# Moving work within a fixed schedule: key terms after the first probabilities, expert activations ahead of the block's last rows

## The diff under test

It has two groups of edits. In the attention, VectorE computes the probabilities of step 0 right after the scan for the second chunk; the second chunk's key terms, TensorE's transpose of them, and the copy to their place come later, inside step 0. In the blocks, TensorE's order at the start of a block is changed, ScalarE and VectorE take the first activations ahead of the rest of a block's x, and the loops over the experts of these two engines are written out.

```diff
@@ TensorE, step(n)
+                if n == 0:
+                    pe.wait_ge(ucol_first, 1)
+                    turn_early_terms(1)
                 if more:
                     turn_outputs(n)
@@ TensorE, mlp_block(t)
                     mlp_own(t, 0)
+                    mlp_own(t, 1)
                     first_downs(t - 1, FT - 2)
-                    mlp_own(t, 1)
+                    other_halves(mlp_pair(t, 0))
                     last_downs(t - 1)
-                    other_halves(mlp_pair(t, 0))
                     other_halves(mlp_pair(t, 1))
@@ TensorE, expert_block(e, t): blocks after the first
                     expert_own(e, t, 0)
                     expert_down(*before, 3, LOW_FIRST, 8)
+                    other_halves(expert_pair(e, t, 0))
                     expert_own(e, t, 1)
                 else:
...
                     last_downs(NBLK - 1)
-                other_halves(expert_pair(e, t, 0))
-                other_halves(expert_pair(e, t, 1))
-                if n == 0:
+                    other_halves(expert_pair(e, t, 0))
+                    other_halves(expert_pair(e, t, 1))
                     pe.wait_ge(x2_read, NBLK)
                 expert_down(e, t, 0, LOW_FIRST, 1)
+                if n > 0:
+                    other_halves(expert_pair(e, t, 1))
                 expert_own(e, t, 2)
@@ TensorE, before the steps
-            pe.wait_ge(ucol_first, 1)
-            turn_early_terms(1)
@@ ScalarE
             with act.Fori(1, NBLK) as t:
-                block_outputs(t - 1)
                 copy_a(t, 0, False)
+                block_rest(t - 1)
+                block_high(t - 1)
                 copy_a(t, 1, False)
...
-            block_outputs(NBLK - 1)
+            block_rest(NBLK - 1)
+            block_high(NBLK - 1)
+            for f in range(2):
+                expert_high(0, f)
             rest_outputs(NBLK - 1)
             act.wait_ge(x2_ready, NBLK)
-            with act.Fori(0, E) as e:
...
+            for f in range(2, EFT):
+                expert_high(0, f)
+            for n in range(1, E * NBLK):
+                for f in range(EFT):
+                    expert_high(n, f)
@@ VectorE, attention
             then(nc.vector.tensor_tensor_scan(e_cb[:, 0, 1:P], ...))
-            then(nc.vector.tensor_tensor(e_u[:, own(1)], g_i[:, own(1)], g_m[:, after(1)], ALU.subtract))
-            nc.vector.tensor_tensor(e_u[:, own(1)], e_u[:, own(1)], e_cb[:, 0, :], ALU.subtract).then_inc(early_u, 1)
-            then(nc.vector.tensor_tensor(e_cb[:, 1, :], ...))
+            def second_terms():       # the two e_u instructions
...
             def early_parts():
                 dve.wait_ge(cum_clear, 1)
+                then(nc.vector.tensor_tensor(e_cb[:, 1, :], ...))
...
             probabilities(0, 0)
             probabilities(0, 1)
             early_parts()
-            key_terms(1)
+            second_terms()
             dve.wait_ge(late_decays, 1)
             nc.vector.tensor_tensor_scan(l_cum[:, 0, 1:P], ...).then_inc(late_c, 1)
-            for n in range(STEPS):
+            update_memory(0)
+            probabilities(1, 0)
+            key_terms(1)
+            probabilities(1, 1)
+            normalise(0)
+            for n in range(1, STEPS):
                 step(n)
@@ VectorE, blocks
             with dve.Fori(1, NBLK) as t:
-                block_outputs(t - 1)
                 product_ab(t, 0)
+                block_rest(t - 1)
+                block_low(t - 1, 0)
                 product_ab(t, 1)
+                block_low(t - 1, 1)
...
-            block_outputs(NBLK - 1)
+            block_rest(NBLK - 1)
+            for k in range(2):
+                block_low(NBLK - 1, k)
+            for f in range(2):
+                expert_low(0, f)
             rest_outputs(NBLK - 1)
             dve.wait_ge(p_step, 4)
             dve.wait_ge(acc_clear, 1)
-            with dve.Fori(0, E) as e:
-                with dve.Fori(0, NBLK) as t:
...
+            for f in range(2, EFT):
+                expert_low(0, f)
+            add_tiles(0)
+            for n in range(1, E * NBLK):
+                for f in range(EFT):
+                    expert_low(n, f)
+                add_tiles(n)
```

More of the change, by code:

```diff
@@ L1030, in high_part, with block_rest @@
                 nc.scalar.copy(act_h[:, j % 2, :], prod[:, j % 2, :]).then_inc(abh_ready, 1)
-            def block_outputs(t):
+            def block_rest(t):
                 act.wait_ge(low_run, RUNS * t + RUNS)
@@ L1036, in block_outputs, with block_high @@
                 nc.scalar.copy(rest[:, :], bank[6][REST:P, :]).then_inc(rest_copied, 1)
+            def block_high(t):
                 for k in range(2):
@@ L1072, in _, with expert_high @@
                 later_outputs(t)
-            block_outputs(NBLK - 1)
+            def expert_high(n, f):
+                act.wait_ge(h_ready, EFT * n + f // 2 * 2 + 2)
+                nc.scalar.activation(act_part(f, 0), bank[f % 4][:, :], ACT.Relu).then_inc(hh_ready, 1)
+            block_rest(NBLK - 1)
+            block_high(NBLK - 1)
+            for f in range(2):
+                expert_high(0, f)
             rest_outputs(NBLK - 1)
             act.wait_ge(x2_ready, NBLK)
-            with act.Fori(0, E) as e:
[L1078 to L1081, removed]
+            for f in range(2, EFT):
[3 more added lines that the diff above has]
+                    expert_high(n, f)
         @block.vector
@@ L1130, in _ @@
             then(nc.vector.tensor_tensor_scan(e_cb[:, 0, 1:P], ones[0:2 * H, 1:P], e_t[:, P + 1:2 * P], 0.0, ALU.mult, ALU.add))
-            then(nc.vector.tensor_tensor(e_u[:, own(1)], g_i[:, own(1)], g_m[:, after(1)], ALU.subtract))
-            nc.vector.tensor_tensor(e_u[:, own(1)], e_u[:, own(1)], e_cb[:, 0, :], ALU.subtract).then_inc(early_u, 1)
-            then(nc.vector.tensor_tensor(e_cb[:, 1, :], e_cb[:, 0, :], e_t[:, P:P + 1].to_broadcast([2 * H, P]), ALU.add))
+            def second_terms():
+                then(nc.vector.tensor_tensor(e_u[:, own(1)], g_i[:, own(1)], g_m[:, after(1)], ALU.subtract))
+                nc.vector.tensor_tensor(e_u[:, own(1)], e_u[:, own(1)], e_cb[:, 0, :], ALU.subtract).then_inc(early_u, 1)
             def early_parts():
                 dve.wait_ge(cum_clear, 1)
+                then(nc.vector.tensor_tensor(e_cb[:, 1, :], e_cb[:, 0, :], e_t[:, P:P + 1].to_broadcast([2 * H, P]), ALU.add))
                 then(nc.vector.tensor_copy(cum3[0:2 * H, 1], e_cb[:, :, :]))
@@ L1238, in low_part, with block_rest, block_low @@
                 nc.vector.tensor_tensor(act_l[:, j % 2, :], prod[:, j % 2, :], act_h[:, j % 2, :].bitcast(F32), ALU.subtract).then_inc(abl_ready, 1)
-            def block_outputs(t):
+            def block_rest(t):
                 dve.wait_ge(rest_copied, t + 1)
                 nc.vector.tensor_tensor(rest[:, :], rest[:, :], bank[6][0:REST, :], ALU.add).then_inc(rest_ready, 1)
[L1244 to L1247, removed]
+            def block_low(t, k):
+                dve.wait_ge(x2_hi, 2 * t + (k + 1))
+                last = nc.vector.tensor_tensor(x_part(t, 1, k), bank[4 + k][:, :], x_part(t, 0, k).bitcast(F32), ALU.subtract)
+                if k == 1:
+                    last.then_inc(x2_read, 1)
             def rest_outputs(t):
@@ L1292, in _, with expert_low, add_tiles @@
                 later_outputs(t)
-            block_outputs(NBLK - 1)
+            def expert_low(n, f):
+                dve.wait_ge(hh_ready, EFT * n + (f + 1))
+                nc.vector.scalar_tensor_tensor(act_part(f, 1), bank[f % 4][:, :], 0.0, act_part(f, 0).bitcast(F32),
+                                               ALU.max, ALU.subtract).then_inc(hl_ready, 1)
+            def add_tiles(n):
+                e, t = divmod(n, NBLK)
+                for k, i in enumerate(TILE_ORDER):
+                    if k < 2:
+                        dve.wait_ge(y_ready, n + 1)
+                    else:
+                        dve.wait_ge(block_done, n + (NBLK + 2))
+                    y = acc[:, (TPB * t + i) * DM:(TPB * t + i + 1) * DM]
+                    share = prob[:, TPB * t + i, e:e + 1]
+                    nc.vector.scalar_tensor_tensor(y, bank[4 + i][:, 0:DM], share, y, ALU.mult, ALU.add).then_inc(acc_ready, 1)
+            block_rest(NBLK - 1)
[3 more added lines that the diff above has]
+                expert_low(0, f)
             rest_outputs(NBLK - 1)
```

## The program it belongs to

```python
for t in range(S):                       # attention, all in float32
    m_new = np.maximum(f_gate[:, :, t] + m, i_gate[:, :, t])
    f_stab = np.exp(f_gate[:, :, t] + m - m_new)
    i_stab = np.exp(i_gate[:, :, t] - m_new)
    C = f_stab * C + i_stab * outer(vt, kt)
    n = f_stab * n + i_stab * kt
    y[:, :, t] = sigmoid(o_gate) * (C @ qt) / np.maximum(np.abs(n @ qt), 1.0)
x = (x @ w_a) * (x @ w_b) @ w_out        # 1536 x 320, 1536 hidden
p = domain_probs / (domain_probs.sum(-1, keepdims=True) + 1e-09)
for e in range(4):                       # 1024 hidden
    h = np.maximum(x @ w1[e], 0.0)
    out += p[:, e:e + 1] * (h @ w2[e])
```

## Baseline

| What | before |
|---|---|
| time, median of 3 (range) | 614.06 us (612.88 to 616.14) |
| the profiled execution: its time, its span | 613.16 us, 611.4 us |
| PE busy, share of the span | 598.2 us, 98% |
| DVE, ACT, POOL busy | 207.5, 156.4, 197.4 us |
| chain that ended last | PE 90%, POOL 4%, DVE 2% |
| its largest lines | L699 42% (up products), L866 28% (expert downs), L764 9% |
| first scores (L518): start, length | 7.39 us, 1.16 us |
| product network's last up product group; first expert down | 266.62 us for 3.33 us (with the first expert's); 274.54 us |

### One profiled run, no edit

One profiled execution on the slowest core, in us unless ns is written; L12 is line 12 of the kernel. 1 busy time (PEld: TensorE's weight loads), 2 busy tenths in 40 slices (PEclk: granted clock), 3 DMA queues, 4 the chain that ended last, 5 costly groups with the idle time before them and its releaser, 6 DMA issues.

```text
span 611.4 us, 14934 instructions
## 1 busy us (share of the span) xinstructions
PE 598.2 (98%) x6339; PEld 553.4 (91%) x6339; DVE 207.5 (34%) x392; ACT 156.4 (26%) x356; POOL 197.4 (32%) x200
## 2 busy tenths in 40 slices
PE   8999999999999999979999999999999999999997
PEld 5887787878999999959999999999999999999996
DVE  7577543255323322251213121213222131212132
ACT  5788531223212321230112111112021121111120
POOL 7887698885000000048400058200187000000000
PEclk8999999999999999998999999999999999999999
DMA  7975233222000000013200013100022000001011
GB/s 203 269 245 153 64 92 98 72 82 78 1 1 2 1 1 1 1 36 88 68 2 1 2 39 102 52 1 1 2 91 65 2 1 1 2 1 45 1 44 44
DMA packets 19931, 31.46 MB, mean 51 GB/s; under 512 B 3456, under 2 KB 12736, under 8 KB 19872
## 3 DMA queue, kind: packets, MB, share of 16 engines
q1 hardware_dynamic: 19840, 30.51, 16.9%
q10 hardware_dynamic: 32, 0.05, 0.0%
HBM read 28.43 MB, written 1.97 MB: 50 GB/s over the span
## 4 chain that ended last, share of the span: by engine, by line
PE 90%; POOL 4%; DVE 2%; issue 1%; ACT 1%; DMA 1%; DVEq 0%; SPq 0%; ACTq 0%; POOLq 0%
PE bank L699 42%; PE bank L866 28%; PE bank L764 9%; PE bank L518 2%; PE bank L567 2%; POOL wab L349 2%; POOL wab L346 1%; PE bank L597 1%; PE bank L489 1%; PE bank L551 1%; PE bank L506 1%; PE bank L672 1%; PE bank L583 1%; ACT xx L1038 1%; PE bank L537 1%
## 5 line engine op out<-in xcount | busy, mean ns | idle before, releaser
L699 PE MATMUL bank<-xx,wab 64*128 64x512 f32 x1740 | 222.5, 388 | 1.3 <-POOL wab L349 0.7
L699 PEld LDWEIGHTS bank<-xx,wab 64*128 64x128 f32 x1740 | 188.5, 184 | 13.9 <-issue 1.6
L346 POOL TENSOR_TENSOR wab<-raw,zeros 128x768 fp32r<-128x768 f32 (+2 forms) x32 | 40.3, 1260 | 183.5 <-PE bank L764 120.9
L699 PE MATMUL bank<-xx,ex 64*128 64x512 f32 x720 | 90.9, 393 | 0.0
L699 PEld LDWEIGHTS bank<-xx,ex 64*128 64x128 f32 x720 | 75.4, 187 | 5.4 <-ACT prod L1023 0.2
L1081 ACT ACTIVATE act_h<-bank 128x512 fp32r<-128x512 f32 x48 | 26.1, 596 | 204.8 <-PE bank L699 201.5
L1304 DVE SCALAR_TENSOR_TENSOR act_l<-bank,act_h 128x512 fp32r<-128x512 f32 x48 | 30.9, 686 | 120.4 <-ACT act_h L1081 120.4
L764 PE MATMUL bank<-act_h,wout 64*128 64x512 f32 x360 | 70.1, 386 | 0.0
L1234 DVE TENSOR_TENSOR prod<-prod,bank 128x512 f32<-128x512 f32 x36 | 24.7, 685 | 105.6 <-ACT prod L1023 105.1
L764 PE MATMUL bank<-act_l,wout 64*128 64x512 f32 x216 | 56.2, 387 | 0.3 <-DVE act_l L1238 0.3
L1304 DVE SCALAR_TENSOR_TENSOR more<-bank,more 128x512 fp32r<-128x512 f32 x48 | 30.9, 686 | 71.3 <-ACT more L1081 71.3
(11 more groups left out here) (130 smaller groups left out, 661.5 us busy)
## 6 DMA issues: line engine op xcount, KB each, us to landing
raw<-w SPq DMA_DIRECT2D x16, 320.0 KB, 3.0
raw<-w SPq DMA_DIRECT2D x16, 256.0 KB, 2.6
nat_s<-nat SPq DMA_DIRECT2D x12, 324.0 KB, 4.9
qk_s<-qk SPq DMA_DIRECT2D x24, 160.0 KB
raw<-w SPq DMA_DIRECT2D x16, 128.0 KB, 2.7
tok<-o_gate SPq DMA_DIRECT2D x6, 320.0 KB, 5.9
raw<-w_out SPq DMA_DIRECT2D x6, 320.0 KB, 3.0
raw<-w_a SPq DMA_DIRECT2D x4, 384.0 KB, 4.2
```

The source lines that it names most:

```text
L346: nc.gpsimd.tensor_tensor(hi, src, zero, ALU.add).then_inc(piece_hi, 1)
L699: return nc.tensor.matmul(psums[m][:, :], w[m][n][HALVES[r]], x[lo][k][HALVES[r]], start=start, stop=stop, skip_group_check=True)
```

## A guess before measuring

TensorE, busy 98% of the span, was taken to bound the kernel, so only waits and the lower clock behind them could be won. Terms 4.3 + 3.2 + 0.9 + 1.5 = 9.9 us gave 604.2 us, range 602.0 to 608.0.

## On the chip

The kernel now needs 1.8% less time.

The changed kernel took 603.23 us (median of 4, 601.58 to 603.33) beside 613.54 us for the kernel before in the same sessions (median of 4, 612.88 to 616.14). The ratio is 0.9823, with a 95% interval of 0.980 to 0.9846. By the ratio 10.9 us were won (9.4 to 12.3), by the two medians 10.3 us; 9.9 us were forecast.

The account below looks back on a forecast made before the run.

Parts of the forecast that it names:

- the first expert block: TensorE's 4.6 us wait for the first low part nearly goes; downs begin near 270.2 us, 4.3 us won.
- The clock's price: Behind the first expert block's wait, 6 us at 0.52 of the clock become full clock, worth about 3.2 us.
- The attention's term: First attention step: probabilities start 0.95 us sooner and TensorE's wait shrinks; 0.9 to 2.3 us won, likeliest 1.5.
- The other 11 expert blocks have no wait to win: Expert blocks after the first: their new order keeps the products, and no gain was counted.
- The network's term: Network blocks: two waits for products, 0.7 us, lose their cause; with smaller ones, 0.9 us won.
- The feared loss: In the 11 later expert blocks, a 1.1 us wait each would add 12 us, giving 616 us; slower: chance 0.02.

## Looking back

### Why the prediction was right, and where two of its terms were not

**The main cause of the outcome is the first expert block.** It was forecast that TensorE's wait of 4.6 us for the first low part (VectorE makes it behind ScalarE's high part of the same activation) would go, since both engines had the x of 256 columns some 3.5 us before the rest of x was done, and that the 6 us at 0.52 of the clock behind it would run at full clock. With ScalarE and VectorE taking the first two activations ahead of the rest of x, and nothing else changed, the kernel took 605.56 us, beside 612.28 us before, ratio 0.9882 (0.9847 to 0.9917), or 7.2 us out of the change's 10.9. In the profiles the wait fell from 4.6 to 0.2 us, the first down products came 4.4 us sooner (forecast 4.3), and 2.8 us more were won by full clock up to the third pair's products (forecast 3.2).

**The clock's price was a little too high, because it was read from one execution.** With the wait left in place and filled with 20 unused products, TensorE was at full clock behind it, and the kernel took 1.8 us less (0.6 to 2.9), not 3.2. The forecast's own profile had lost 2.8 us at half clock there; two other profiles with the same wait lost 2.6 and 1.4 us, and in the last of them the mean clock of those 6 us was 0.81 instead of 0.52. The Trainium skill, "TensorE: Matmul & The Clock Gate", Part 1, says that the gate knows two levels only, half and full; the rows agree in whole slices at 0.50 or 1.00, and means such as 0.81 are mixtures of the two.

**The attention's term, 1.5 us, was wrong: no gain from it can be measured.** The forecast was that the first probabilities start 0.95 us sooner, that a half clock behind them may not come, and that this lead reaches the end of the attention, from where GpSimd's weight pieces pass it on. The last part of this chain held: the network's group that waits for GpSimd's piece came 28.7 to 28.8 us after the attention's last turn in every profile. The step that failed was the one in between, which took the attention behind its first step as free to move. Moving the attention's work alone gave 613.53 us beside 612.28 us, a ratio of 1.0016 (0.9997 to 1.0036), and the change without it a ratio of 0.9820, beside 0.9823 with it. Near 53 us TensorE pauses in the middle of a run of score products, and it does so with the old attention too: in six profiles that group began between 50.8 and 51.4 us, and its last four products came between 52.5 and 53.1 us. With the loads of four weight pieces cut to a twelfth the pause was gone and the kernel took 600.11 us, 1.9 to 3.1 us less than the kernels that it is compared with. The start was not sure either: the first wait fell from 1.27 to 0.54 us, but with the old attention it was 0.4 us, without half clock, in the two profiles in which the first scores came late. What the attention's part would be worth under such light loads was not tried.

**"The other 11 expert blocks have no wait to win" was wrong too.** The step that failed was to take a busy PE for a PE without waits. With TensorE's new order in these blocks alone the kernel took 611.10 us beside 612.28 us, 1.5 us by the ratio (0.9975, 0.996 to 0.999), and the period of a block went from 28.01 to 27.84 us. In the old order the weight load ahead of the first down products sat idle for 0.31 us and began 0.81 us after the start of the first low part, which takes some 0.65 us, while the matmul row showed no gap. The Trainium skill, "Perfetto Trace Analysis", section "Tensor Engine Instruction", says that the end of a TensorE instruction is estimated from its size and not observed; the trace agrees, with a busy share of 299.00 of 299 us over a stretch that had such a wait in each block. The written-out loops of ScalarE and VectorE were not the reason: with them and the old order the period stayed at 28.01 us.

**The network's term, 0.9 us, is half of what the profiles show.** It was the sum of the waits that the profile lists, and these waits did go. From a group of up products early in the network (near 101 us) to the first expert's 28 "other" products the kernel before took 165.7 us and the changed kernel 163.9 us, which is 1.8 us less, and no wait of TensorE for a product or a low part is left there. The same stretch is 165.7 to 167.0 us in all five profiles with the old order of the network, and 163.9 to 164.1 us in all three with the new one. No run had this part alone, so that the rest of it is again time hidden behind modelled ends of products is likely and not shown.

**The feared loss did not come.** Moving the first downs of a block nearer to VectorE's additions was the way to 616 us. The low part was begun at 322.72 us in such a block, and for the weight load of the downs, at 323.53 us, no idle time is listed. It begins 0.81 us after the low part, as in the old order, so the spare time may be small.

So that 604.2 us came this close to 603.23 is in part luck: 1.5 us for the attention were not there, and some 2.4 us in the later blocks and the network were not forecast. As an estimate from these runs and profiles, the parts add up without the attention: 7.2 us for the first expert block, 1.5 for the later ones and 1.8 for the network are 10.5 of the 10.9 us.

### What to carry to other kernels

Where an engine makes several results for one consumer, look for the one wait that gathers them all: letting the first two activations go ahead of an addition that they do not need was worth 7.2 us, with nothing computed faster. Ask of every wait of a few microseconds on TensorE what clock follows it, and read that from more than one execution. Before a lead in an early stage is counted at the end, look for something later that does not move with it, such as a pause under crowded loads; and look for waits in the weight-load row as well, since the matmul row can show a full engine.

### What the runs showed of the hardware that had not been expected

- TensorE can pause inside a run of products that wait for no semaphore: 0.4 to 1.3 us at a time, seven times in six profiles with the DMA engines busy 0.90 to 0.92 of the time from 20 to 50 us; not at all in the two profiles with 0.85 and 0.70. Each pause ended 2.4 to 2.6 us after a packet of 16 KB on the queue called "instruction". One pause was followed by a stretch at half clock (a mean of 0.76 from 50 to 56 us), the five at the same place in the other profiles were not.
- The same code at the start of the attention was at half clock for seven or for three to four slices of 1 us behind a wait of 1.27 us, and for none behind a wait of 0.4 us. In the profiles with the attention of the kernel before this moves the transpose of the late key terms between 19.54 and 22.05 us. It is likely a part of the spread of the kernel before, 610.36 to 615.25 us over 25 runs.
